# Seven of eight W3 tiles turned on VectorE, ten half tiles of them inside the rational layer, and the token sums of the fold in another order

**Trace summary.** The page is one execution under the profiler, slowest core; times in us unless marked ns, Lnnn a source line. Parts: engine busy times, 40 slices in busy tenths (PEclk is TensorE's granted clock), DMA queues, the critical chain, the costliest instruction groups (busy, mean ns, idle before and its releaser), DMA issues.

```text
span 731.6 us, 13314 instructions
## 1 busy us (share of the span) xinstructions
PE 721.4 (99%) x5059; PEld 602.3 (82%) x5059; DVE 541.2 (74%) x874; ACT 433.3 (59%) x770; POOL 352.3 (48%) x263
## 2 busy tenths in 40 slices
PE   8899999999999999999999999999999999999998
PEld 6667777777767788888888888887889999999898
DVE  7988888888854577768767777678896555577982
ACT  4367767666646778878666687774443323234542
POOL 5168787887885646752222223441004566553032
PEclk9999999999999999999999999999999999999999
DMA  8334555545421352000000023504301111000111
GB/s 173 75 83 124 151 124 148 151 110 147 116 55 35 114 163 77 1 1 0 1 1 1 1 51 69 111 0 114 61 29 30 30 30 30 30 0 16 44 58 58
DMA packets 84863, 47.79 MB, mean 65 GB/s; under 512 B 47360, under 2 KB 78272, under 8 KB 84800
## 3 DMA queue, kind: packets, MB, share of 16 engines
q1 hardware_dynamic: 84016, 46.75, 25.1%
q10 hardware_dynamic: 784, 0.20, 0.1%
HBM read 28.35 MB, written 3.15 MB: 43 GB/s over the span
## 4 chain that ended last, share of the span: by engine, by line
PE 92%; DVE 3%; SPq 2%; ACT 1%; issue 1%; DMA 0%; POOL 0%; DVEq 0%; ACTq 0%
PE psum L1502 91%; DVE psum L2037 1%; PE psum L1507 1%; DVE MROW L2037 1%; SPq L1441 1%; DVE OPS L1972 1%; SPq L1424 0%; DMA BQS<-NMT 0%; PE psum L796 0%; DVE psum L2005 0%; ACT P L1814 0%; PE psum L1580 0%; POOL G L580 0%; SPq L1401 0%; DVE psum L2018 0%
## 5 line engine op out<-in xcount | busy, mean ns | idle before, releaser
L580 POOL TENSOR_TENSOR G<-TT,G 128x512 fp32r<-128x512 f32 x47 | 61.2, 1302 | 150.0 <-ACT G L455 150.0
L2202 POOL TENSOR_TENSOR PSUMS<-PSUMS,P 128x768 f32<-128x768 f32 x64 | 108.2, 1691 | 17.2 <-ACT P L1814 9.2
L1814 ACT ACTIVATE P<-psum 128x768 f32<-128x768 f32 x96 | 76.3, 809 | 46.4 <-PE psum L1502 46.1
L2037 DVE TENSOR_REDUCE psum<-psum 128x1 f32<-128x768 f32 x90 | 86.4, 960 | 19.6 <-PE psum L1502 18.6
L1502 PE MATMUL psum<-G,WSPLIT 128*128 128x512 f32 x360 | 86.8, 390 | 0.2 <-POOL G L580 0.2
L1502 PE MATMUL psum<-XT,WSPLIT 128*128 128x512 f32 x360 | 86.5, 389 | 0.0
L503 DVE SCALAR_TENSOR_TENSOR HH<-UU,ABSB,psum 128x512 f32<-128x512 f32 x48 | 35.9, 747 | 67.9 <-ACT TT L433 67.8
L1502 PEld LDWEIGHTS psum<-G,WSPLIT 128*128 128x128 f32 x360 | 67.3, 188 | 15.2 <-POOL G L580 0.9
L1502 PEld LDWEIGHTS psum<-XT,WSPLIT 128*128 128x128 f32 x360 | 67.6, 188 | 14.0
L1502 PE MATMUL psum<-P,V 128*32 128x194 f32 x1536 | 76.0, 332 | 0.1
L1502 PE MATMUL psum<-XT,SW 128*128 128x384 f32 x384 | 71.7, 334 | 0.0
(11 more groups left out here) (175 smaller groups left out, 1518.2 us busy)
## 6 DMA issues: line engine op xcount, KB each, us to landing
W3R<-in_moe_w SPq DMA_DIRECT2D x32, 128.0 KB, 3.3
RAWF<-in_moe_w SPq DMA_DIRECT2D x16, 256.0 KB, 3.2
RAWQK<-in_q SPq DMA_DIRECT2D x16, 192.0 KB, 3.2
BQS<-OPS SPq DMA_DIRECT2D x16, 192.0 KB, 3.5
OPS<-OPS SPq DMA_DIRECT2D x16, 192.0 KB, 4.0
V<-in_v SPq DMA_DIRECT2D x16, 192.0 KB, 2.7
XT<-XH SPq DMA_DIRECT2D x64, 48.0 KB, 2.3
XT<-XL SPq DMA_DIRECT2D x64, 48.0 KB, 2.0
```

The source lines that it names most:

```text
L580: nc.gpsimd.tensor_tensor(G[:, n % 2, 1, :], TT[:, n % 4, :], G[:, n % 2, 0, :].bitcast(F32), ALU.subtract).then_inc(g_lo, 1)
L1814: nc.scalar.activation(P32[:, (2 * u + n) % 4, :, 0:QS].rearrange("p (x y) n -> p x y n", x=2), score_banks(u, n).rearrange("p x (y n) -> ...
L2037: nc.vector.tensor_reduce(rows[:, n:n + 1], maxima_banks(u, n), AX.XY, ALU.max).then_inc(sm_free, 1)
L2202: nc.gpsimd.tensor_tensor(total, P32[:, (2 * u) % 4, :, 0:QS] if n == 1 else total, P32[:, (2 * u + n) % 4, :, 0:QS], ALU.add).then_inc(p_ ...
```

**Timings so far.**

| what | value |
|---|---|
| time, median of 3 | 734.07 us (733.75 to 734.2) |
| profiled execution | 733.37 us, span 731.6 us |
| PE busy | 721.4 us, 99% of the span |
| DVE busy | 541.2 us, 74% |
| ACT busy | 433.3 us, 59% |
| POOL busy | 352.3 us, 48% |
| granted TensorE clock | full in all 40 slices |
| chain that ended last | PE 92%, DVE 3%, DMA queue 2%, ACT 1%, issue 1% |

**Computes.**

```python
# q, k, v: (2, 8, 768, 64), so x has 1536 tokens of 512 values
x = attention(q, k, v, centroids)            # masked to equal clusters
# rational layer: w_in (512, 2048), w_out (2048, 512)
h = x @ w_in
g = (a[0] + a[1]*h + a[2]*h**2 + a[3]*h**3) / (1 + abs(b[0])*abs(h) + abs(b[1])*h**2 + 1e-6)
y = g @ w_out
# bilinear layer: w1, w2 (512, 1024), w3 (1024, 1024), w_out (1024, 512)
out = ((y @ w1) * (y @ w2) @ w3) @ w_out
```

**Change tried.** Half tiles 2 to 15 are turned on VectorE and only 0 and 1 on TensorE, ahead of the folds. VectorE turns two half tiles at the end of each of iterations 42 to 46 of the rational layer (before: one in each of 45 and 46), the other four after the two first rests as before (now 12 to 15 in place of 4 to 7), and none between the folds (before: two). The tiles of w3 are loaded into three rotating slots as those come free, all but tile 0 in the layout for VectorE, and the loads of w1 and w2 follow them. The turned half tiles go to other places of W3T, each as the weights of the rational layer that lie there have been used last. `SUMS_STEP` has other counts (both sum to 28), with one step ahead of the first `w3_rest` of the fold, and two waits on `ft_free` are added at the rounding of the folded weight.

```diff
@@ rational_vector
-                if LAST - 3 <= n < LAST - 1:
-                    turn_w3(dve, n - LAST + 5)
+                if LAST - 6 <= n < LAST - 1:
+                    for half in range(2):
+                        turn_w3(dve, 2 * (n - LAST + 7) + half)
...
-            for n in range(4, 8):
+            for n in range(12, FOLDS):
                 turn_w3(dve, n)
@@
-        TURNED = range(2, 10)
+        TURNED = range(2, FOLDS)
+        W3_SLOT = (0, 1, 2, 3, 1, 2, 3, 1)
+        W3_LOADS = (1, 1, 1, 1, 2, 2, 2, 3)
+        W3_PLACE = ((0, 0), (0, 1), (0, 2), (0, 3), (1, 2), (0, 4), (1, 3), (1, 4), (0, 5), (1, 5), (0, 6), (1, 6), (0, 7), (1, 7))
@@ later_loads
             for i in range(4, 8):
-                if i == 4:
-                    sp.wait_ge(ft_ready, 2)
-                    load_blocks(i)
-                else:
-                    sp.wait_ge(w3_turned, 2 * (i - 4))
-                    load_plain(i)
-                if i == 4:
-                    load_pair(0)
-                    load_pair(1)
-            for f in range(2, NF2):
+                sp.wait_ge(w3_turned, 2 * (i - 3) if i < 7 else 8)
+                load_blocks(i)
+            for f in range(NF2):
                 load_pair(f)
@@
-        SUMS_STEP = (0, 0, 2, 1, 2, 0, 2, 1, 0, 1, 3, 2, 4, 3, 2, 5)
+        SUMS_STEP = (0, 1, 3, 2, 2, 0, 2, 2, 1, 1, 2, 2, 2, 2, 2, 4)
@@ transpose_w3
-            if n < 2:
-                pe.wait_ge(g_ready, LAST - 3 + n)
-            else:
-                pe.wait_ge(ft_free, n - 1)
+            pe.wait_ge(g_ready, LAST - 3 + n)
@@ turn_w3
-            dve.wait_ge(out_done, 2 * NF + (8 if n < 6 else 10))
+            e, at = W3_PLACE[n - 2]
+            dve.wait_ge(out_done, 2 * NF + 7 + 2 * e + at // 4)
@@ bilinear_products
             for n in range(FOLDS):
                 fold(n)
-                if TURNED.stop <= n + 2 < FOLDS:
-                    transpose_w3(pe, n + 2)
@@ fold_hi (ScalarE)
                 act.wait_ge(fold_done, 2 * i + 2)
+                if i == 0:
+                    act.wait_ge(ft_free, 3)
@@ bilinear_vector
+            for at in sums_of(1):
+                sum_step(at)
             for n in range(2, FOLDS):
                 w3_rest(dve, n)
...
-                if n in (3, 4):
-                    turn_w3(dve, n + 5)
@@ fold_rest (VectorE)
             dve.wait_ge(fc_hi, i + 1)
+            if i + 1 < NF2:
+                dve.wait_ge(ft_free, 2 * i + 3)
```

More of the change, by code:

```diff
@@ L629, in load_plain @@
                 for g in range(4):
-                    sp.dma_start(W3R[:, i % 4, :].rearrange("p (j x c) -> p j x c", x=4, c=QUAD)[:, :, g, :],
-                                 w3[i * P:(i + 1) * P, g * 2 * P:(g + 1) * 2 * P].rearrange("p (j c) -> p j c", c=QUAD)).then_inc(ld_w3[i % 4], 16)
+                    sp.dma_start(W3R[:, W3_SLOT[i], :].rearrange("p (j x c) -> p j x c", x=4, c=QUAD)[:, :, g, :],
+                                 w3[i * P:(i + 1) * P, g * 2 * P:(g + 1) * 2 * P].rearrange("p (j c) -> p j c", c=QUAD)).then_inc(ld_w3[W3_SLOT[i]], 16)
             def load_blocks(i):
                 for g in range(4):
-                    sp.dma_start(W3R[g * QUAD:(g + 1) * QUAD, i % 4, :].rearrange("p (x n) -> p x n", x=4),
-                                 w3[i * P:(i + 1) * P, g * 2 * P:(g + 1) * 2 * P].rearrange("(x r) n -> r x n", x=4)).then_inc(ld_w3[i % 4], 16)
+                    sp.dma_start(W3R[g * QUAD:(g + 1) * QUAD, W3_SLOT[i], :].rearrange("p (x n) -> p x n", x=4),
+                                 w3[i * P:(i + 1) * P, g * 2 * P:(g + 1) * 2 * P].rearrange("(x r) n -> r x n", x=4)).then_inc(ld_w3[W3_SLOT[i]], 16)
             sp.wait_ge(out_done, 2 * NF + 6)
@@ L789, in transpose_w3 @@
             if half == 0:
-                pe.wait_ge(ld_w3[i % 4], 64 * (i // 4 + 1))
-            if n < 2:
-                pe.wait_ge(g_ready, LAST - 3 + n)
-            else:
-                pe.wait_ge(ft_free, n - 1)
+                pe.wait_ge(ld_w3[W3_SLOT[i]], 64 * W3_LOADS[i])
+            pe.wait_ge(g_ready, LAST - 3 + n)
             for j in range(4):
                 last = nc.tensor.transpose(psum[:, n % 2, j * P:(j + 1) * P],
-                                           W3R[:, i % 4, (half * 4 + j) * P:(half * 4 + j + 1) * P], IDENT)
+                                           W3R[:, W3_SLOT[i], (half * 4 + j) * P:(half * 4 + j + 1) * P], IDENT)
             last.then_inc(ft_ready, 1)
         def w3_part(n):
-            return W3T[:, (n - 2) // 4, 4 + (n - 2) % 4, :] if n in TURNED else psum[:, n % 2, :]
+            return W3T[:, W3_PLACE[n - 2][0], W3_PLACE[n - 2][1], :] if n in TURNED else psum[:, n % 2, :]
         def turn_w3(dve, n):
             i, half = n // 2, n % 2
-            dve.wait_ge(ld_w3[i % 4], 64 * (i // 4 + 1))
-            dve.wait_ge(out_done, 2 * NF + (8 if n < 6 else 10))
+            dve.wait_ge(ld_w3[W3_SLOT[i]], 64 * W3_LOADS[i])
+            e, at = W3_PLACE[n - 2]
+            dve.wait_ge(out_done, 2 * NF + 7 + 2 * e + at // 4)
             nc.vector.transpose(w3_part(n).rearrange("p (j x r) -> p j x r", j=4, x=4),
-                                W3R[:, i % 4, :].rearrange("p (x j c) -> p j x c", x=4, j=8)[:, 4 * half:4 * half + 4]).then_inc(w3_turned, 1)
+                                W3R[:, W3_SLOT[i], :].rearrange("p (x j c) -> p j x c", x=4, j=8)[:, 4 * half:4 * half + 4]).then_inc(w3_turned, 1)
         def round_w3(act, n):
@@ L816, in round_w3 @@
             else:
-                act.wait_ge(ft_ready, n + 1 if n < 2 else n - 7)
+                act.wait_ge(ft_ready, n + 1)
             if n >= 2:
```

**Effect.** The kernel needs nearly the same time, 0.45% less.

In the first series the changed kernel takes 730.4 us (median of 6 runs, 729.65 to 730.88) and the kernel before 733.63 us (median of 6, the three of the table and three more). The ratio is 0.9955, 95% interval 0.9942 to 0.9968: 3.2 us faster, clear of noise.

The account below looks back on a forecast made before the run. The prediction took TensorE, without a gap through the folds, to bound the kernel where the change acts. From 734.07 us it subtracted 2.9 us for the removed transposes, giving 731.2 us, with an 80% range of 730.6 to 732.5 us.

Parts of the forecast that it names:

- The prediction had 2.9 us: In the folds on TensorE: removing 24 transposes, six groups of four at 0.48 us net each, takes off 2.9 us.
- two turns of half tiles fit into VectorE's idle time: Rational layer, iterations 42 to 46: a second turn of 0.70 us fits into 0.96 us idle, some 0.3 us to spare.
- VectorE could follow folds 2.72 us apart: In the folds: VectorE's work averages about 2.5 us per fold, at most about 3.3, which two buffers should absorb.
- the range around the sum: Whole kernel: 80% range of 730.6 to 732.5 us around the forecast of 731.2 us.
- The way to a slower kernel that the prediction named: In the folds: fourteen VectorE rests each 0.35 us late add 4.9 us, giving 736.1 us; chance of slower 0.04.

**Why the mechanism was right and the range too narrow.**

The main cause of the measured gain: 24 TensorE transposes, in six groups of four between the matmuls that fold w3 into w_out, are gone, and TensorE was the engine without a gap there. In the traces the sixteen folds took 46.43 us with them and 43.52 us without, 2.91 us less. The prediction had 2.9 us, from the folds with and without transposes in the trace of the kernel before. With 24 transposes put back that nobody reads, and all else as changed, the folds took 46.43 us again and the kernel 734.29 us against 734.18 us for the kernel before.

The prediction said that two turns of half tiles fit into VectorE's idle time in an iteration of the rational layer, with some 0.3 us to spare. That was right: of the 0.96 us idle with one turn, 0.37 us is left in each of the five iterations, and TensorE waits nowhere in them. It was a close fit. With a third turn VectorE fell 0.11 us behind per iteration and the folds started 0.50 us later.

That VectorE could follow folds 2.72 us apart was right too. The forecast was 2.5 us of its work per fold; from 520 to 540 us it was busy for 18.2 us of 20, which is 2.48 us per 2.72 us. But this rests on the new order of the token sums, the other work that VectorE does beside the folds, which the prediction named without giving it a price: with the old order put back alone the folds took 44.44 us, 0.92 us more, because VectorE's parts of the last half tiles came late.

The step that failed is the range around the sum. The prediction took 734.07 us, the median of three runs, as the starting point, subtracted 2.9 us and allowed 0.6 us below the result, without a term for how far the medians of few runs differ from one set of runs to the next. In the series of the comparison the kernel before measured 733.63 us over six runs and the changed kernel 730.4 us. Against the forecast that is 0.44 us in the starting point and 0.3 us in the gain, which read 3.2 us. No trace ties either difference to the change: the folds account for 2.91 us, and from the folds' end to the end of the kernel nothing moved. All 70 runs of the kernel before lie between 732.54 and 736.23 us, with a standard deviation of 0.9 us and a mean of 734.03 us. The 23 runs of the changed kernel have a mean of 730.93 us, which lies inside the forecast range. So 734.07 us was by luck close to the long-run mean, and it was the six runs of the first series that came out low for both kernels. From these spreads, a median of six moves by some 0.4 us (an estimate), and the difference of two such medians by more; the three medians of the gain read 3.2, 3.0 and 2.7 us, and the two means differ by 3.1 us. A lower bound only 0.6 us below the sum had little room for that. The three runs shown ahead of the prediction spanned 0.45 us and hid it.

The place where the traces of single runs differ is far from the change, in the attention stage: how late the first 42 us end (41.33 to 42.87 us) and how long TensorE waits for the transfer of the row maxima (0 to 1.9 us). What is left of the start of the folds without these two moves by 0.4 us over seven traces. Why the two vary from run to run was not tried, and the traces cover 2.1 us of the 3.7 us over which the 70 runs spread.

The way to a slower kernel that the prediction named, VectorE as the pace of the folds, was real but small: it showed up as 0.92 us with the old order of the sums. In versions with one fold moved ahead of the last output products of the rational layer, TensorE waited 1.65 or 0.66 us for VectorE.

**What to carry to other kernels.**

An operation costs what it takes on the engine that has no gap where it stands: a group of four transposes cost 0.48 us between matmuls that followed each other without a wait, and two, eight or sixteen transposes made no difference some 35 us earlier, at the end of the rational layer, where TensorE waited for the other engines. Before moving work to a second engine, count that engine's work per step at the new, faster pace, and spread what can be moved: here that was worth 0.92 of 2.91 us. And when a forecast of half a per cent starts from three runs, the range has to hold how far medians of a few runs move. Here runs of one kernel spread over 3.7 us, and three of them happened to lie within 0.45 us.

**What was not expected of the hardware.**

A transpose on TensorE (128x128 fp32) is listed with 272 ns, and four of them with 0.60 us, but a group cost 0.48 us of the stream, 0.12 us each: the listed lengths of neighbours overlap. The Trainium skill, "TensorE: Matmul & The Clock Gate", section "Part 4: PE-mode transpose", gives about 275 ns for one within a kernel, beside a figure for bf16; the listed 272 ns agree with that, but the price in a full stream was less than half of it. Whoever had counted 24 times 272 ns would have forecast 6.5 us.

A turn on VectorE (128x512 in blocks of 32x32, listed with 0.67 to 0.70 us) lengthened the row by 0.60 to 0.62 us when it followed another, but a third one in an iteration made the iteration only 0.11 us longer where 0.37 us had been idle. Taking the idle time as all the room that is left gave 0.23 us. The rows show where the other 0.12 us lay: the operation behind the three turns starts 1.81 us after they do, though they are listed with 1.89 us, so 0.08 us of it overlaps them, and the operation behind that follows 0.04 us sooner than it did after a wait.
